# Mixture of experts: fixed units of 448 rows in place of tiles of 128

### What is the reference?

```python
def _moe_ref(x, w_in, w_out) -> np.ndarray:
    h = x @ w_in
    r = np.maximum(h, 0.0)
    g = r * r
    return (g @ w_out).astype(np.float32)
...
def _moe2_ref(x, w_gate, w_noise, noise, w1, w2) -> np.ndarray:
    ...
    logits = x @ w_gate
    noise_scale = np.log1p(np.exp(x @ w_noise))
    noisy_logits = logits + noise_scale * noise
    top2 = np.argpartition(-noisy_logits, 2, axis=1)[:, :2]
    ...
    for e in range(E):
        for k in range(2):
            mask = top2[:, k] == e
            ...
            h = np.maximum(x[mask] @ w1[e], 0.0)
            out[mask] += top2_w[mask, k, None] * (h @ w2[e])
    return out.astype(np.float32)
```

### What does the change do?

An expert's rows are now taken in one unit of 448 rows, whatever the expert's count: eight units in an unrolled sequence with static addresses, and after them a run-time loop over further units, for experts with more than 448 rows. A unit's rows are loaded as four overlapping tiles of 128 (at 0, 64, 192 and 320; the second tile's first 64 rows repeat the first's, and get weight 0 in the result by the tile `own`). Layer 1 has the expert's weights stationary and up to 448 tokens moving, so the hidden values come out already transposed, and ReLU with the high part is one instruction of ScalarE for each of 8 blocks of 128 hidden features; the hidden transposes are gone. Layer 2 is as before, four tiles of rows per unit. Unit 0 is computed in two parts, columns 0 to 191 (from the first two groups' rows alone, if there are that many) and 192 to 447. The table's unused rows are prefilled with pad rows during the dense stage (eight regions of 448 rows), before the first scatter; the closing pads after the counts are left to the run-time loop. The fourth piece of expert 0's weights is now split inside the dense stage. Stores and weight loads keep their sizes; there are 32 stores for the eight units.

```diff
 COL_W, COL_TOK = DM, DM + N_EXP
 ROW = DM + N_EXP + 4
-MAX_TILES = (2 * N_TOK - N_EXP) // P + N_EXP
-TABLE = MAX_TILES + 1
-FIRST, SPLIT1, SPLIT2 = 1, 2, 4
+UNIT = 448
+ROWS_OFF = [0, 64, 192, 320]
+UT = len(ROWS_OFF)
+EARLY = ROWS_OFF[1] + P
+REGION = N_TOK + UNIT
+OVER = (2 * N_TOK - 1) // UNIT
+STEPS_MORE = -(-N_TOK // UNIT) - 1
+X_BANKS, H_BANKS, Y_BANKS = [4, 5], [0, 1, 2], [3, 6]
...
+        xg = exp.place("xg", [P, UT, ROW], F32)
+        xgT_hi = exp.place("xgT_hi", [P, DC, UNIT], F32R)
+        h_at = exp.at
+        hT_hi = exp.place("hT_hi", [P, HALF_F, UNIT], F32R)
+        hT_lo = exp.place("hT_lo", [P, HALF_F, UNIT], F32R)
+        x2T_last = nc.alloc_sbuf_tensor_at("x2T_last", [P, GROUP], F32, offset=h_at)
+        xgT_lo = Memory(nc, gT_at, gT_end).place("xgT_lo", [P, DC, UNIT], F32R)
+        y_sb = exp.place("y_sb", [P, 2, DM], F32)
...
+        USES = 8
+        def bank_uses(part):
+            if part is None:
+                return [(i, [i], slice(0, UNIT), UNIT) for i in range(HALF_F)]
+            cols = slice(0, EARLY) if part == 0 else slice(EARLY, UNIT)
+            return [(4 * part + i, [2 * i, 2 * i + 1], cols, cols.stop - cols.start) for i in range(HALF_F // 2)]
+        def rows_of(t):
+            return slice(ROWS_OFF[t], ROWS_OFF[t] + P)
+        def new_rows(t):
+            skip = P // 2 if t == 1 else 0
+            return slice(ROWS_OFF[t] + skip, ROWS_OFF[t] + P), slice(skip, P)
...
+            for e in range(N_EXP):
+                for at in range(0, UNIT, P):
+                    n = min(P, UNIT - at)
+                    sp.dma_start(expert_rows[e * REGION + at:e * REGION + at + n, :], pad_rows[0:n, :]).then_inc(prefilled, 16)
...
+            def load_rows(u, first, t0, t1):
+                for t in range(t0, t1):
+                    sp.dma_start(xg[:, t, :], expert_rows[bass.ds(first + ROWS_OFF[t], P), :]).then_inc(xg_in, 16)
+            def load_weights(e, slot):
+                for i in range(4):
+                    sp.dma_start(piece(w_raw, slot, i), expert_source(e, i).rearrange("p c f -> p c f")).then_inc(w_piece[i], 16)
             sp.wait_ge(m_l1, FC1 * GROUPS)
-            with sp.If(early > P - 1):
+            with sp.If(early > EARLY - 1):
                 sp.wait_ge(scattered, 16 * 2 * GT * (GROUPS - 1))
-                sp.dma_start(xg[:, :], expert_rows[0:P, :]).then_inc(xg_in, 16)
-            sp.wait_ge(pads_known, 1)
-            with sp.Fori(0, N_EXP) as e:
-                row = sp.value_load(pad_at[0:1, bass.ds(e, 1)], min_val=0, max_val=N_EXP * CAP - P)
-                sp.dma_start(expert_rows[bass.ds(row, P), :], pad_rows[:, :]).then_inc(padded, 16)
...
-                sp.dma_start(xg[:, :], expert_rows[bass.ds(row, P), :]).then_inc(xg_in, 16)
-            with sp.If(early < P):
-                all_sent()
-                sp.dma_start(xg[:, :], expert_rows[0:P, :]).then_inc(xg_in, 16)
+                load_rows(0, 0, 0, 2)
+            sp.wait_ge(m_l2, FC1 * GROUPS)
+            load_weights(1, 1)
+            sp.wait_ge(scattered, 16 * 2 * TOK_TILES)
+            with sp.If(early < EARLY):
+                load_rows(0, 0, 0, 2)
+            load_rows(0, 0, 2, UT)
+            for u in range(1, N_EXP):
+                sp.wait_ge(e_xT, UT * u)
+                sp.wait_ge(e_meta, 4 * u)
+                load_rows(u, u * REGION, 0, UT)
+                if u + 1 < N_EXP:
+                    sp.wait_ge(e_l2, UT * u)
+                    load_weights(u + 1, (u + 1) % 2)
...
+            def store(n, s, t):
+                pool.indirect_dma_start(out=out, out_offset=bass.IndirectOffsetOnAxis(ap=meta_tok[:, s, t:t + 1], axis=0),
+                                        in_=y_sb[:, n % 2, :], in_offset=None, compute_op=ALU.add,
+                                        bounds_check=CAP - 1).then_inc(y_stored, 16)
+            pool.wait_ge(out_zeroed, 16 * (CAP // P))
+            for u in range(N_EXP):
+                for t in range(UT):
+                    n = UT * u + t
+                    pool.wait_ge(e_y, n + 1)
+                    pool.wait_ge(e_meta, 4 * u + 2 * (t // 2) + 2)
+                    store(n, u % 2, t)
+                    pool.wait_ge(y_stored, 16 * (n + 1))
             pool.wait_ge(tables_ready, 1)
-            tiles = pool.value_load(tables[0:1, T_ALL:T_ALL + 1], min_val=1, max_val=MAX_TILES)
...
+            def input_hi(u, t):
+                act.wait_ge(e_xT, UT * u + t + 1)
+                to, at = new_rows(t)
+                act.activation(xgT_hi[:, :, to], ps[:, X_BANKS[t % 2], :].rearrange("p (c s) -> p c s", c=DC)[:, :, at],
+                               ACT.Copy).then_inc(e_xT_hi, 1)
+            def hidden_hi(u, use):
+                i, fs, cols, n = use
+                act.wait_ge(e_l1, USES * u + i + 1)
+                act.activation(hT_hi[:, fs[0]:fs[-1] + 1, cols],
+                               ps[:, H_BANKS[i % 3], 0:len(fs) * n].rearrange("p (f s) -> p f s", s=n), ACT.Relu).then_inc(e_h_hi, 1)
+            def result_out(u, s, t):
+                n = UT * u + t
+                act.wait_ge(e_l2, n + 1)
+                act.wait_ge(e_meta, 4 * u + 2 * (t // 2) + 2)
+                if not isinstance(n, int) or n > 1:
+                    act.wait_ge(y_stored, 16 * (n - 1))
+                act.activation(y_sb[:, t % 2, :], ps[:, Y_BANKS[t % 2], :], ACT.Copy, scale=meta_w[:, s, t:t + 1]).then_inc(e_y, 1)
...
+            for use in bank_uses(0):
+                hidden_hi(0, use)
+            result_out(0, 0, 0)
+            result_out(0, 0, 1)
+            input_hi(0, 2)
+            input_hi(0, 3)
+            for use in bank_uses(1):
+                hidden_hi(0, use)
+            for t in range(UT):
+                input_hi(1, t)
+                split_hi(1, t, 48)
+                if t >= 2:
+                    result_out(0, 0, t)
+            for u in range(1, N_EXP):
+                for use in bank_uses(None):
+                    hidden_hi(u, use)
+                for t in range(UT):
+                    if u + 1 < N_EXP:
+                        input_hi(u + 1, t)
+                        split_hi((u + 1) % 2, t, 16 * (u + 3))
+                    result_out(u, u % 2, t)
+            act.wait_ge(tables_ready, 1)
+            over = act.value_load(tables[0:1, T_ALL:T_ALL + 1], min_val=0, max_val=OVER)
...
+            def hidden_lo(u, use):
+                i, fs, cols, n = use
+                dve.wait_ge(e_h_hi, USES * u + i + 1)
+                dve.scalar_tensor_tensor(hT_lo[:, fs[0]:fs[-1] + 1, cols],
+                                         ps[:, H_BANKS[i % 3], 0:len(fs) * n].rearrange("p (f s) -> p f s", s=n), 0.0,
+                                         hT_hi[:, fs[0]:fs[-1] + 1, cols].bitcast(F32), ALU.max, ALU.subtract).then_inc(e_h_lo, 1)
...
+            with dve.If(early > EARLY - 1):
                 input_lo(0, 0)
+                input_lo(0, 1)
+                unit_meta(0, 0, 0, 0, 32)
...
+            make_tables()
+            for u in range(1, N_EXP):
+                for use in bank_uses(None):
+                    hidden_lo(u, use)
+                if u + 1 < N_EXP:
+                    for t in range(UT):
+                        input_lo(u + 1, t)
+                        if t % 2:
+                            dve.wait_ge(y_stored, 16 * UT * u)
+                            unit_meta(u + 1, (u + 1) % 2, u + 1, t // 2, 64 * (u + 2))
+                        split_lo((u + 1) % 2, t, 4 * (u + 2) + t + 1, 16 * (u + 3), w1_ready if t < 2 else w2_ready)
...
+            def input_T(u, t, landed):
+                pe.wait_ge(xg_in, landed)
+                if t >= 2:
...
+                    pe.wait_ge(e_xT_lo, UT * u + t - 1)
                 for c in range(DC):
...
+                    m = pe.transpose(ps[:, X_BANKS[t % 2], c * P:(c + 1) * P], xg[:, t, c * P:(c + 1) * P], ident[:, :])
+                m.then_inc(e_xT, 1)
+            def layer1_use(u, slot, use):
+                i, fs, cols, n = use
+                if i >= 3:
+                    pe.wait_ge(e_h_lo, USES * u + i - 2)
+                for at, f in enumerate(fs):
+                    for k, (w, x) in enumerate(((w_hi, xgT_hi), (w_hi, xgT_lo), (w_lo, xgT_hi))):
+                        for c in range(DC):
+                            m = pe.matmul(ps[:, H_BANKS[i % 3], at * n:(at + 1) * n], w[:, slot, l1_cols(c, f * P, P)], x[:, c, cols],
+                                          start=(k == 0 and c == 0), stop=(k == 2 and c == DC - 1))
                 m.then_inc(e_l1, 1)
+            def layer2_tile(u, slot, t, h_at):
+                n = UT * u + t
+                if not isinstance(n, int) or n > 1:
+                    pe.wait_ge(e_y, n - 1)
+                for f in range(HALF_F):
+                    if h_at is not None:
+                        pe.wait_ge(e_h_lo, USES * u + h_at(f))
+                    for k, (a, w) in enumerate(((hT_hi, w_hi), (hT_hi, w_lo), (hT_lo, w_hi))):
```

(178 more changed lines are left out.)

275 lines of the change are left out of this document (73 added, 202 removed).

### What does the profiler show before the change?

The page is one execution under the profiler, slowest core; times in us unless marked ns, Lnnn a source line. Parts: engine busy times, 40 slices in busy tenths (PEclk is TensorE's granted clock), DMA queues, the critical chain, the costliest instruction groups (busy, mean ns, idle before and its releaser), DMA issues.

```text
span 837.7 us, 14386 instructions
## 1 busy us (share of the span) xinstructions
PE 759.9 (91%) x3868; PEld 602.8 (72%) x3869; DVE 377.1 (45%) x967; ACT 312.7 (37%) x603; POOL 103.7 (12%) x85
## 2 busy tenths in 40 slices
PE   3659998999999999999980999999999999999993
PEld 1436665788788887888860888888888888888872
DVE  5988894452221532225555264426244254444120
ACT  2438996342222322233440343325243343343220
POOL 3650000000000030000304001101101101101101
PEclk9759999999999999999995899999999999999996
DMA  7913332200000020005205627253262717362211
GB/s 247 340 54 92 126 94 95 110 1 1 0 1 1 1 103 0 0 0 212 91 14 219 230 45 239 46 184 98 59 230 43 245 39 238 71 218 48 40 25 26
DMA packets 36587, 82.21 MB, mean 98 GB/s; under 512 B 6352, under 2 KB 6352, under 8 KB 36560
## 3 DMA queue, kind: packets, MB, share of 16 engines
q1 hardware_dynamic: 19264, 38.47, 14.0%
q10 hardware_dynamic: 11200, 29.36, 9.7%
q0 software_dynamic: 6096, 14.04, 8.5%
HBM read 62.27 MB, written 19.60 MB: 98 GB/s over the span
## 4 chain that ended last, share of the span: by engine, by line
PE 85%; DVE 5%; issue 4%; ACT 2%; SPq 1%; DMA 1%; DVEq 0%; POOL 0%; ACTq 0%; POOLq 0%
PE ps L1391 20%; PE ps L1356 19%; PE ps L1288 16%; PE ps L1278 15%; PE ps L1399 3%; PE ps L1177 3%; PE ps L1163 3%; PE ps L1201 2%; DVE s_probs L777 2%; PE ps L1346 2%; PE ps L1305 1%; DVE s_probs L745 1%; SPq L382 1%; PE ps L1299 1%; ACT s_probs L517 1%
## 5 line engine op out<-in xcount | busy, mean ns | idle before, releaser
L886 DVE SCALAR_TENSOR_TENSOR g_sb<-ps,g_sb 128x512 f32<-128x512 f32 x48 | 33.2, 692 | 124.1 <-ACT g_sb L569 123.0
L1125 DVE TENSOR_TENSOR hT_lo<-ps,hT_hi 128x1024 fp32r<-128x1024 f32 x29 | 35.5, 1225 | 115.2 <-ACT hT_hi L666 115.2
L484 POOL DMA_INDIRECT out<-y_sb,y_tok x29 | 45.1, 1554 | 330.7 <-ACT y_sb L655 330.7
L569 ACT ACTIVATE g_sb<-ps 128x512 f32<-128x512 f32 x48 | 28.7, 598 | 144.2 <-PE ps L1278 144.2
L655 ACT ACTIVATE y_sb<-ps,meta 128x512 f32<-128x512 f32 x29 | 19.9, 688 | 153.6 <-PE ps L1391 153.6
L1288 PE MATMUL ps<-w_hi,gT_hi 128*128 128x512 f32 x192 | 76.5, 399 | 0.4 <-DVE gT_lo L888 0.3
L1145 DVE TENSOR_TENSOR w_lo<-w_raw,w_hi x28 | 62.9, 2289 | 30.1 <-ACT w_hi L687 30.1
L1288 PE MATMUL ps<-w_lo,gT_hi 128*128 128x512 f32 x192 | 75.9, 395 | 0.0
L1288 PE MATMUL ps<-w_hi,gT_lo 128*128 128x512 f32 x192 | 75.7, 394 | 0.0
L468 POOL DMA_INDIRECT expert_rows<-x_rows,slots_i x24 | 26.1, 1087 | 372.5 <-DVE slots_i L992 366.1
L1391 PE MATMUL ps<-w_hi,hT_hi 128*128 x232 | 62.6, 413 | 2.7 <-DVE hT_lo L1125 2.7
(11 more groups left out here) (186 smaller groups left out, 1278.7 us busy)
## 6 DMA issues: line engine op xcount, KB each, us to landing
w_raw<-w ACTq DMA_DIRECT2D x28, 1024.0 KB, 9.0
xg<-expert_rows SPq DMA_DIRECT2D x30, 262.0 KB, 2.7
k_sb<-kT_near SPq DMA_DIRECT2D x8, 704.0 KB, 4.9
w_raw<-w_in SPq DMA_DIRECT2D x4, 1024.0 KB, 7.6
w_raw<-w_out SPq DMA_DIRECT2D x4, 1024.0 KB, 12.6
w_raw<-w SPq DMA_DIRECT2D x4, 1024.0 KB, 8.1
out<-pad_rows SPq DMA_DIRECT2D x13, 256.0 KB, 9.2
q_sb<-qT SPq DMA_DIRECT2D x8, 384.0 KB, 3.7
```

What stands on the lines that cost most here:

```text
L484: pool.indirect_dma_start(out=out, out_offset=bass.IndirectOffsetOnAxis(ap=y_tok[:, :], axis=0), in_=y_sb[:, :], in_offset=None, compute_o ...
L569: act.activation(g_sb[:, b, :], ps[:, 4 + b, :], ACT.Relu).then_inc(m_relu, 1)
L886: dve.scalar_tensor_tensor(g_sb[:, b, :], ps[:, 4 + b, :], 0.0, g_sb[:, b, :], ALU.max, ALU.mult).then_inc(m_sq, 1)
L1125: dve.tensor_tensor(hT_lo[:, :, :].rearrange("p c s -> p (c s)"), ps[:, 2:4, :].rearrange("p a b -> p (a b)"), hT_hi[:, :, :].rearrange("p ...
```

### How fast was the old version?

| | before |
|---|---|
| median of the runs | 842.13 us |
| the profiled execution's span | 837.7 us |
| TensorE matmul busy | 759.9 us, 91%, 3868 instructions |
| VectorE busy | 377.1 us, 45% |
| ScalarE busy | 312.7 us, 37% |
| GpSimd busy | 103.7 us, 12% |
| mean granted clock of TensorE | 0.957 of full speed |
| DMA | 82.21 MB, mean 98 GB/s |

### Faster or slower?

New time over old: 0.9585, so faster.

The kernel after took 805.81 us (median of 4 runs, 803.47 to 808.84), beside 841.64 us for the kernel before in the same session (839.35 to 842.53): 35.8 us less, a ratio of 0.9585 with a 95% interval of 0.9552 to 0.9619.

The account below looks back on a forecast made before the run. TensorE was taken to bound the expert stage: 461 us, plus 35 for the first unit's remainder and 307 for seven units, ends near 803; with some 3 us more tail and 2 to 4 us of waits, 825 us, range 811 to 842.

Parts of the forecast that it names:

- The wait between the stages is filled by the first unit's early part: Before the expert stage: the first unit's 192-row part and two result tiles (19 + 11 us) fill TensorE's 23.2 us wait.
- An expert's unit takes 43.8 us: Expert stage: layer 1 19.9 us, layer 2 22.5, 16 transposes about 1.4; the seven later units take 307 us.
- After 461 us 35 us of the first unit remain: First unit after the wait: 256-row part 20 us, two result tiles 11, transposes with their split 4.
- The 192-column part: First unit's early layer 1, needing only rows of groups 0 and 1: 19 us from about 427 us.
- New waits between engines, 2 to 4 us: An allowance of 2 to 4 us for engines newly waiting on each other after the change.
- A longer tail of 3 us, because the last stores wait for each other: Kernel's end: some 3 us more, as last stores wait for each other, 4.8 us landing plus 1.55 issue.
- The strongest way to the other side, an expert with over 448 rows,: After the units: the general loop runs once, nothing overlapped, some 75 us, for about 900 us; slower overall had 0.11.

### Why was the forecast right in direction and too small?

The kernel after took 35.8 us less because TensorE, which sets the time of the expert stage, waits less and has less to do; there are two large gains and a smaller one, and a loss stands against them.

The first gain is the filled wait. TensorE had stood still for 23.2 us between the dense and the expert stage, waiting for rows, and now computes a part of the first expert in that time which needs only earlier rows. From 427 us to the end all its waits add up to 26.6 us before and to 4.8 us after. With the early part taken back alone the kernel took 831.3 us in place of 805.8, 25.5 us more, and its waits came to 30.4 us, 21.4 of them for rows. This price is above the gain over the kernel before, since that kernel too had computed 5.7 us of the first expert early, and the edit removed all early work.

The second gain is the 232 transposes of hidden rows that are gone: with 224 of them put back alone the kernel took 830.3 us, 24.5 us more.

With both taken back it took 855.1 us, which is 14.6 us more than the 840.4 us of the kernel before beside it. The main loss in this is layer 2 with 32 row tiles in place of 29: with three tiles' worth of its matmuls left out the kernel took 790.6 us, 15.2 us less. The rest was not tried apart. Read from the traces, the tail is 3 us longer and the missing early work of the kernel before is 5.7 us. Against these stand about 9 us of matmul time, the smaller gain, an estimate from starts at the full clock: all of layer 1 takes about 158 us in place of 165 (29 tiles of 5.68 us), and a row tile of layer 2 takes 5.60 us in place of 5.69. Together this comes to 15 us, beside the 14.6 measured.

Point by point, what the forecast said:

- **The wait between the stages is filled by the first unit's early part.** Right. In the stretch from 427 us to about 462 TensorE was busy for 10.1 us before and 33.4 us after. The part ended at 463.5 us and not by 461; the 2.5 us are about the 2.3 us by which this trace was late already at the end of the dense stage. Not counted in the forecast was the clock, and by what follows it is no part of the gain. Before, the mean granted clock of 0.81 in the 13 us behind the wait says that about 5 us of matmuls ran at the half level, which cost about 2.5 us; after, the mean of 0.86 in the 36.5 us of the early part says about 10 us, which cost about 5 us (estimates from these means).
- **The prefilled pads** were given no time of their own. In the kernel before they alone bring 5.4 us (835.6 against 841.0 us); beside the early part they are not what fills the wait.
- **An expert's unit takes 43.8 us.** It took 43.2 us (490.5 to 533.7 us and on), with no idle time of TensorE: 448-column matmuls start every 0.203 us (forecast 0.207) and 512-column ones every 0.229 us (forecast 0.234, read in the kernel before; why they are faster is not known). Over seven units, the last of them without transposes for a next one, the stretch was 300.9 us (490.5 to 791.4) and not 307: 6 us.
- **After 461 us 35 us of the first unit remain.** This is the step that failed most. It priced the 96 matmuls of 256 columns at 20 us, about 0.2 us each, as much as the forecast gave to 448 columns. Its own rule for 448, 0.234 us less the missing columns at 2.4 GHz, would have given 0.127 us and 12 us in all. They start every 0.118 us, so the part took 11.4 us (466.3 to 477.7), and the whole remainder 27.0 us (463.5 to 490.5): 8 us. The 192-column part was priced at 19 us by the same mistake, and its 96 matmuls took 14.7 us (433.7 to 444.5 and 448.1 to 452.0), with some of them at the half level of the clock; this lay in time that was waiting before, and did not show in the sum.
- **New waits between engines, 2 to 4 us.** None in the seven units. The one new wait, 3.1 us for VectorE, lies in the stretch that was already waiting before.
- **A longer tail of 3 us, because the last stores wait for each other.** The size was right and the cause wrong. The last store does start when the one before it has landed, but that is only 1.0 us behind the end of its copy, beside 0.9 us before. The tail grew behind that store, from 10.7 to 13.9 us. GpSimd now reads the table of further units only then (the read starts at 798.2 us, after the store has landed), and goes through the empty loop; before it had read the table ahead of its loop of tiles. That this order makes the 3 us is an argument from the trace; it was not tried.
- **The strongest way to the other side, an expert with over 448 rows,** did not happen: the trace has 32 stores, exactly the eight units.

So the mechanism was right and three terms of the sum were too large: 8 us in what remained of the first unit, nearly all of it the 256-column matmuls, 6 us in the seven later units, and 3 us of waits that never came. That makes 17 of the 19 us between 825 and 805.8; the last 2 lie within the spread between traces and medians.

The forecast does not say where its 0.2 us came from. One reading that leads there is the record of a weight load, which lasts 0.188 us, and each of these matmuls has one. But loads overlap. Their records in the same stretch of after, four in 0.54 us, start every 0.118 us too:

```profile
467.22 0.54 PEld L1400 LDWEIGHTS ps<-xgT_hi,w_lo 128*128 128x128 f32 x4
467.69 0.54 PEld L1400 LDWEIGHTS ps<-xgT_hi,w_hi 128*128 128x128 f32 x4
468.16 0.54 PEld L1400 LDWEIGHTS ps<-xgT_lo,w_hi 128*128 128x128 f32 x4
```

The Trainium skill ("TensorE: Matmul & The Clock Gate", section "LDWEIGHTS (loading the stationary operand)") gives a load the time of its columns at 1.2 GHz, by which, as an estimate, 128 columns take 107 ns. The trace is in keeping with that: with 192 columns matmuls start every 0.112 us (44 of them from 439.58 to 444.50 us), hardly faster than with 256. The Trainium skill's section "Back-to-back issue gap" on the same page gives N / 2.4 + 2.5 ns for the isolated gap, an estimate of 109, 189 and 216 ns for 256, 448 and 512 columns; measured here were 118, 203 and 229 ns, a little more each. For a stream of pairs of a load and a matmul, which these are, the same section of the Trainium skill gives 131 ns for 512 columns; here it was 229 ns, and the measurement decides.

### What carries over to other kernels?

When TensorE is busy without a gap, count its instructions at the pace of their starts: eight transposes at 0.88 us, a row tile of layer 2, 24 matmuls, at 5.6 us. Padding is paid in the same coin as the transposes saved, and here a unit size that adds three tiles of padding gave back 15 of 50 us. A wait between two stages is best filled with work that needs only the earlier data; making the waited-for transfer a little shorter (5 us here) is worth much less than filling the wait (TensorE waits 22 us less in all). When a part of a change is taken back to price it, look at what the kernel before had in its place: here it had early work of its own, and the price came out above the gain. Do not take the length of a record for its price: look at the distance of starts in the nearest shape, take off the missing columns by one rule for every width in the sum, and where no such shape ran, give the range.

### What did the runs show of the hardware?

- In these traces the pace of split-float32 matmuls at the full clock is nearly linear in the moving columns from 512 down to 256 (0.229, 0.203 and 0.118 us for 512, 448 and 256), and flattens below: 0.112 us for 192. Each of them had a weight load of 128 columns of its own.
- The clock of TensorE fell and rose while its records show no gap. The stretches of after (the second number is the length, then follow the busy time of TensorE, of its weight loads and of the other engines; the granted clock is the third number from the right):

```profile
429.50:433.70 4.20, 4.20 (x36) 4.20 (x34) 1.50 (x5) 0.79 (x2) 0.00 (x0) 0.87 1.02 414
433.70:439.00 5.30, 5.30 (x26) 5.30 (x27) 3.06 (x16) 2.99 (x4) 0.00 (x0) 0.50 0.89 329
439.00:445.00 6.00, 6.00 (x53) 5.94 (x52) 2.21 (x13) 1.47 (x4) 0.00 (x0) 0.97 0.02 6
```

  Up to 433.7 us TensorE ran the router's small matmuls of 16 moving columns; then the 128 x 192 ones of unit 0 began at the half level (1.2 GHz), 0.21 us apart, and went on at 0.112 us once the full level (2.4 GHz) was back near 439 us. This cost some 2.5 us (25 matmuls at twice the distance). A second such stretch, 449.6 to 452.8 us, came behind the 3.1 us wait for VectorE. What sets the fall off is not shown: in the kernel before the same small matmuls were followed by 512-column ones at a granted clock of 1.00 up to the long wait, and with the prefilled pads alone the clock fell near 431.7 us, within those 512-column matmuls.
- A queue on the critical path hid a second one just behind it: taking 12.9 us of serial pad writes off the path shortened the wait by 3.1 us, because the indirect scatters, one every 1.27 us, ended almost as late.
